# Slot records 4 to 9 read first on a semaphore of their own, the later ones behind the second expert's weights

**Profiler page.** One profiled execution on the slowest core, in us unless ns is written; L12 is line 12 of the kernel. 1 busy time (PEld: TensorE's weight loads), 2 busy tenths in 40 slices (PEclk: granted clock), 3 DMA queues, 4 the chain that ended last, 5 costly groups with the idle time before them and its releaser, 6 DMA issues.

```text
span 707.5 us, 14790 instructions
## 1 busy us (share of the span) xinstructions
PE 654.7 (93%) x4245; PEld 531.6 (75%) x4246; DVE 450.5 (64%) x1057; ACT 325.5 (46%) x699; POOL 218.8 (31%) x306
## 2 busy tenths in 40 slices
PE   2999999999899999999999898649999979999993
PEld 2888888888688888878888676538788767778782
DVE  5898989887338989899999855343222277273221
ACT  2777777777244444444444641422122265162120
POOL 3766576665011312221153433111111111111111
PEclk9999999999999999999999999969999998999998
DMA  6233433431300101010132232253111177140110
GB/s 164 83 100 116 129 104 94 127 99 44 120 30 31 60 30 59 30 60 31 46 91 102 82 99 100 82 197 101 44 44 44 44 259 248 64 149 30 44 45 24
DMA packets 33575, 61.01 MB, mean 86 GB/s; under 512 B 9713, under 2 KB 10865, under 8 KB 33410
## 3 DMA queue, kind: packets, MB, share of 16 engines
q1 hardware_dynamic: 29602, 50.06, 22.3%
q0 software_dynamic: 3936, 10.51, 4.6%
HBM read 47.24 MB, written 13.84 MB: 86 GB/s over the span
## 4 chain that ended last, share of the span: by engine, by line
PE 82%; DVE 5%; SPq 4%; issue 4%; ACT 2%; DMA 1%; POOL 0%; DVEq 0%; ACTq 0%; POOLq 0%
PE OE L1558 14%; PE H L1444 14%; PE HE L1558 13%; PE OUT L1454 12%; PE ring L1358 7%; PE O L1373 7%; PE S L1347 6%; PE HTP L1552 2%; PE TR L1474 2%; PE S L1340 2%; SPq L317 2%; SPq L427 1%; PE XTP L1536 1%; DMA raw<-in_w 1%; DVE wx L1207 1%
## 5 line engine op out<-in xcount | busy, mean ns | idle before, releaser
L1558 PE MATMUL OE<-wx,t_hi 128*128 (+1 forms) x320 | 105.0, 410 | 16.7 <-DVE t_lo L1226 15.6
L1558 PE MATMUL HE<-wx,x_hi 128*128 (+1 forms) x320 | 104.3, 408 | 1.2 <-DVE x_lo L1221 0.9
L504 POOL TENSOR_SCALAR prob<-prob,rinv 128x512 f32<-128x512 f32 (+2 forms) x144 | 84.4, 605 | 60.0 <-DVE rinv L857 60.0
L611 ACT ACTIVATE prob<-S,nmax 128x512 f32<-128x512 f32 (+2 forms) x144 | 77.8, 561 | 32.6 <-DVE nmax L849 32.6
L1454 PE MATMUL OUT<-wx,t_hi 128*128 128x512 f32 x288 | 90.7, 396 | 1.0 <-DVE t_lo L954 1.0
L964 DVE SCALAR_TENSOR_TENSOR dot<-x,emb_b 128x512 bf16<-128x512 f32 x120 | 90.7, 791 | 0.0
L1444 PE MATMUL H<-wx,x_hi 128*128 128x512 f32 x288 | 82.4, 409 | 2.2 <-DVE x_lo L924 1.9
L1558 PEld LDWEIGHTS OE<-wx,t_hi 128*128 128x128 f32 x320 | 58.0, 191 | 29.1 <-issue 17.8
L849 DVE TENSOR_REDUCE nmax<-S 128x1 f32<-128x512 f32 (+2 forms) x144 | 65.7, 510 | 11.1 <-PE S L1350 10.6
L1558 PEld LDWEIGHTS HE<-wx,x_hi 128*128 128x128 f32 x320 | 58.0, 190 | 18.2 <-issue 7.3
L747 ACT ACTIVATE scr<-HE 128x512 f32<-128x512 f32 x40 | 23.9, 597 | 103.0 <-PE HE L1558 102.0
(11 more groups left out here) (200 smaller groups left out, 1187.6 us busy)
## 6 DMA issues: line engine op xcount, KB each, us to landing
raw<-in_w SPq DMA_DIRECT2D x40, 512.0 KB, 4.8
k_raw<-in_kT SPq DMA_DIRECT2D x16, 288.0 KB, 3.1
x_rows<-x SPq DMA_DIRECT2D x18, 256.0 KB, 2.3
vm<-in_v_main SPq DMA_DIRECT2D x16, 256.0 KB, 2.5
wraw<-in_w_moe SPq DMA_DIRECT2D x16, 256.0 KB, 3.1
x_rows_ahead<-x SPq DMA_DIRECT2D x14, 256.0 KB, 2.1
q_raw<-in_qT SPq DMA_DIRECT2D x16, 144.0 KB, 3.0
q_raw<-in_qT SPq DMA_DIRECT2D x16, 128.0 KB, 2.7
```

Of the source, the lines that this page charges most:

```text
L504: nc.gpsimd.tensor_scalar(p, p, rinv[:, r:r + 1], 1.0, ALU.mult, ALU.mult).then_inc(norm_done, 1)
L611: nc.scalar.activation(prob[:, POFF[name]:POFF[name] + width], scores_of(name), ACT.Exp, bias=nmax[:, r:r + 1], accum_out=psum_[:, r:r + 1 ...
L1558: mm = T.matmul(to, x[:, k, :], wx[:, bass.ds(par, 1), part, chunk, :].rearrange("p o n -> p (o n)"), start=(first and n == 0), stop=(last ...
```

**Old kernel.**

| what | value |
|---|---|
| time, median of 3 (range) | 710.92 us (708.29 to 711.23) |
| profiled execution: time, span | 709.21 us, 707.5 us |
| mean granted TensorE clock | 0.973 |
| TensorE busy | 654.7 us, 93% |
| VectorE busy | 450.5 us, 64% |
| ScalarE busy | 325.5 us, 46% |
| GpSimd busy | 218.8 us, 31% |
| chain that ended last | PE 82%, DVE 5%, SPq 4%, issue 4%, ACT 2%, DMA 1% |

**Computes.**

```python
# attention: batch 4, 8 heads, 576 positions, head dimension 64, blocks of 64
scores = where(block_i >= block_j, scale * q @ k.T, -1e9)
x = softmax(scores) @ v                        # -> 2304 rows x 512
# dense layer: 512 -> 1024 -> 512
h = x @ w_in
solu = h * softmax(h)
x = (layernorm(solu) * g_ln) @ w_out
# experts: one of 8 for each row, 512 -> 1024 -> 512
logits = unit(x) @ unit(expert_emb).T / tau
expert_idx = argmax(logits, axis=1); gate_w = softmax(logits)[expert_idx]
for e in range(8):
    mask = expert_idx == e
    h = maximum(x[mask] @ w1[e], 0.0)
    out[mask] = gate_w[mask, None] * (h @ w2[e])
```

**Change tried.** The records of slots 4 to 9 are read behind the first four weight pairs of the second expert and count on `ld_rec[4]`; those of slots 10 to 27 are read behind its other four pairs and count on the new `ld_rec[5]`. VectorE's loop over slots is cut in two: slots 2 to 7, whose `index` waits for the 6 near records, and slots 8 on, whose `index` waits for the 18 far ones. The loops of the other engines stay as they are.

```diff
-AHEAD, LEAST = 2, 3
+AHEAD, LEAST, NEAR = 2, 3, 10
@@
-        ld_rec = [sem(f"slot_records_loaded{n}") for n in range(5)]
+        ld_rec = [sem(f"slot_records_loaded{n}") for n in range(6)]
@@
-        def over_slots(eng, used, slot):
-
-            with eng.Fori(AHEAD, TILES) as s:
+        def over_slots(eng, used, slot, near_slot=None):
+
+            if near_slot:
+                with eng.Fori(AHEAD, NEAR - 2) as s:
+                    near_slot(s)
+            with eng.Fori(NEAR - 2 if near_slot else AHEAD, TILES) as s:
                 slot(s)
@@
             with sp.If(orders > 1):
                 load_pairs(expert, 2, range(4))
-            for s in range(4, SCOLS):
+            for s in range(4, NEAR):
                 load_records(s, entry(sp, "row0", s, 0, RECORDS - P), ld_rec[4])
             with sp.If(orders > 1):
                 load_pairs(expert, 2, range(4, SPLITS))
+            for s in range(NEAR, SCOLS):
+                load_records(s, entry(sp, "row0", s, 0, RECORDS - P), ld_rec[5])
@@
-            def index(s):
+            def index(s, near=True):
                 dve.wait_ge(g_done, s * 16)
                 dve.wait_ge(xt_ready, s)
                 if type(s) is int:
                     dve.wait_ge(ld_rec[s], 16)
+                elif near:
+                    dve.wait_ge(ld_rec[4], 16 * (NEAR - 4))
                 else:
-                    dve.wait_ge(ld_rec[4], 16 * (SCOLS - 4))
+                    dve.wait_ge(ld_rec[5], 16 * (SCOLS - NEAR))
@@
-            def dve_slot(s, order=None, into=None):
+            def dve_slot(s, order=None, into=None, near=False):
@@
-                index(s + 2)
+                index(s + 2, near)
@@
-            def one_slot(s):
+            def one_slot(s, near=False):
                 split = entry(dve, "split", s, 0, 1)
                 with dve.If(split > 0):
                     order = entry(dve, "order", s, 1, E)
                     other = entry(dve, "spar", s, 0, 1)
-                    dve_slot(s, order, bass.ds(1 - other, 1))
+                    dve_slot(s, order, bass.ds(1 - other, 1), near)
                 with dve.If(split < 1):
-                    dve_slot(s)
-
-            over_slots(dve, used, one_slot)
+                    dve_slot(s, near=near)
+
+            over_slots(dve, used, one_slot, lambda s: one_slot(s, near=True))
```

**Effect.** New time over old: 0.9753, so faster.

The kernel after takes 692.49 us (median; 691.22 to 693.6), against 710.14 us for the kernel before (its three executions of the page before and a fourth): a ratio of 0.9753, 95% interval 0.9725 to 0.9782. The two differences are 17.65 and 13.60 us, 15.6 us in the mean.

What follows compares the result with a forecast made beforehand. It took SyncE's queue of 24 record reads (26.02 us) to bound slot 2; 14.0 us of gap plus 1.4 us of half clock, 15.4 us, less 0.5 to 1 us, took 711 us to 696.0 us, range 693.0 to 699.5.

Steps and rivals of the forecast that it cites:

- TensorE's gap of 14.0 us goes: Slot 2 of the experts: with six reads ahead, VectorE's idle time and TensorE's 14.0 us wait behind it both go.
- as forecast (452.6): Slot 2: the six reads land near 448.4 us, 4 us before VectorE asks for them at 452.6 us.
- 1.4 us more from the stretch at half clock: Slot 2, behind TensorE's gap: without the gap the 2.8 us at 0.50 of the clock goes too, worth 1.4 us.
- The 15.4 us forecast for gap and clock together: Slot 2: TensorE's gap of 14.0 us plus 1.4 us of half clock, 15.4 us off the path.
- 0.5 to 1 us taken back: Slots 2 and 3: weight pairs 4 to 7, loaded and split inside slot 2, may delay slot 3's work; 0.5 to 1 us.
- Nothing paid for the 18 far reads: SyncE's queue: 18 far reads, 19.5 us, move behind pair 7 to about 456 to 476 us; first used at slot 8, no cost.
- The rival: Slot 2: an equally long wait for weight pairs 4 to 7 replaces the records' wait, time stays 711 us; within 0.5% 0.03.
- All the rest of the span put at nothing: Elsewhere in the experts: TensorE is busy without such a gap, so the saving should reach the end.

**Why the direction was right, and why the time fell below the range.**

Slots are the groups of 128 rows in which the experts are worked. "Slots 2 and 3" is the stretch of the span from the start of VectorE's scaling of slot 1's output to that of slot 3's; "slot 11" runs in the same way from slot 10's to slot 11's, and the change does not touch it.

The main cause of the gain: SyncE's queue, not the transfers, held slot 2 of the experts, and it held it twice. It takes 26.02 us to issue 24 record reads. Behind them stood VectorE, which waited 14.92 us for the last record and made TensorE wait 14.00 us; and behind them stood the second expert's last four weight pairs, of which ScalarE must split the last before it runs the relu of slot 3. The change takes both away. With the near reads on a semaphore of their own and the weights still behind all reads, the kernel took 708.9 us against 707.75 for the kernel before (ratio 1.0012, interval 0.9989 to 1.0035): the gap in slot 2 was gone and a wait of 13.96 us for ScalarE stood in slot 3. With three of the four weight pairs moved ahead and the shared semaphore kept, it took 716.5 us (1.012), with VectorE 22.20 us idle for the records. The two parts together give 692.49 us against 710.14 (0.9753), and 694.63 against 708.23 when timed anew (0.9803).

**TensorE's gap of 14.0 us goes: right.** In the trace after, the product runs on from 454.74 to 454.97 us without a break. VectorE copies the index at 452.54 us, as forecast (452.6). The gap itself was 14.00, 11.76 and 13.98 us in three traces of the kernel before.

**1.4 us more from the stretch at half clock: right for the trace that it was read from, small for the others.** The 2.8 us after the gap had a granted clock of 0.50, which is 1.2 GHz; after the change the clock is 1.00, or 2.4 GHz, all through slots 2 and 3. The Trainium skill (TensorE: Matmul & The Clock Gate, section on the HAM clock gate) says that the array's clock has these two levels and falls to the lower one when the engine is idle; by that, the trace agrees, with 0.50 behind each of the gaps of 11.76 to 21.29 us. In the second and third trace of the kernel before the stretch at 0.50 was 5.20 and 5.00 us. The 15.4 us forecast for gap and clock together were 15.35 us of slots 2 and 3 between the first two traces, and 14.46 us in the mean of three traces before and two after. That so even a mean came out of a shorter gap and a longer stretch at half clock is in part luck.

**0.5 to 1 us taken back, as the weight pairs might hold up the work for slot 3: the size was about right, the account of the pairs was not.** TensorE's wait for the relu of slot 3, behind the split of the last pair, was 1.15 us in the second trace of the kernel after and about 0.3 us in the first, where the transposes begin at 462.46 us and, by the pace of the matmuls before them, were due at 462.16. But the prediction booked the moved pairs as a cost only, and took VectorE's wait for the whole hold. The kernel with the own semaphore and the pairs left behind the reads shows that the whole gain hangs on the move as well. A sum made for that half of the change, by the steps of the prediction, would have said 15 us and been wrong by all of it.

**Nothing paid for the 18 far reads, put behind the weights: right.** They run from 457.85 to 476.90 us; the first slot that waits for them, slot 8, goes on at its old pace (slots 4 to 10 took 88.96 us before and 89.22 us after).

**The rival, a wait for the weights as long as that for the records: not for this kernel, but real.** It is what happened, at 13.96 us, as soon as the pairs stayed behind all 24 reads.

**All the rest of the span put at nothing, so the time 696.0 us, between 693.0 and 699.5: this step failed.** Measured were 692.49 us, 3.5 us below the forecast and 0.5 us below the range. The sum took 14.9 us from the time before and put the rest of the span at nothing, since TensorE had no such gap elsewhere. But slot 11 had one of 3.33 us in the trace that the forecast was made from, and there it took 18.57 us, against 17.15 us in the trace after: 1.42 us, the largest part of the miss that a trace shows. It is not the change's doing as far as the traces show, but scatter: slot 11 took 18.57, 16.84 and 17.20 us in three traces of the kernel before, 17.15 and 16.48 us in two of the kernel after, 17.14 and 17.42 us in the two kernels with one part of the change each, and 17.73 us in the one with fourteen near reads. The other parts: the kernel before came out at 710.14 us and not at 710.92, 0.8 us; slots 2 and 3 gave 15.35 us and not 14.9, as the cost taken back hardly came in that trace, 0.4 us; and about 1 us is what the medians differ by beyond the two profiled executions (17.65 against 16.58 us), which stays open.

The second timing gave 13.60 us and 694.63 us, a time inside the range; the two differences are 15.6 us in the mean. So a range that ended 3 us below the forecast was narrow against the scatter of both timings, and that of slots 2 and 3 (40.58 to 43.46 us before) is larger than that of slot 11. The rest of the span, without slots 2, 3 and 11, lies between 645.94 and 646.96 us in all five traces of the two kernels, so there is no second effect of that size. What set the further difference between the two timings was not traced, as both are medians of executions of which only one each has a trace.

**What to carry to other kernels.**

A queue that issues in program order can hold several engines at once, and the first wait can hide the second; count everything that stands behind the long run of issues, and for each engine name the next thing that it must have. Here the near reads' own semaphore was worth nothing without a new place for the weight pairs queued behind the reads (ratio 1.0012), and three of the four pairs moved ahead without that semaphore cost 1.2%. Where a stage waits for many small reads, look at the time between their issues before their landing time, and leave in front only what is needed soon: with fourteen reads in front of the weight pairs in place of six, TensorE waited 4.04 us in the two slots concerned, against 0.3 and 1.15 us. A bound of a few microseconds on a forecast should hold the scatter of the stages that the change doesn't touch, and that of the stage that it does: one trace showed 42.58 us for it, two others 40.58 and 43.46.

**What the runs showed of the hardware.**

- A small read costs the queue more than its size tells: 1 KB, 1.8 us from issue to landing, but one every 1.08 us or so from SyncE (26.02 us for 24). Of that the issue itself is 0.33 us, and the load of its address from a table with the arithmetic on it 0.27 and 0.15 us; the rest lies between these pieces. The Trainium skill (DMA: Bandwidth & Descriptors, section "Issuing engines are not separate DMA queues") says of a sequencer's time to start a DMA that it is "usually small relative to the DMA itself". For reads this small, each with an address of its own, the trace shows otherwise: 1.08 us of the queue for each, more than half of the 1.8 us from issue to landing, and 26.02 us for 24.
  The chain of waits of the kernel before shows one round of it (start, duration, what; L427 is the issue, L317 the load of the address and its arithmetic):

```profile
444.26 0.33 SPq L427
444.64 0.27 SPq L317
444.94 0.15 SPq L317
445.35 0.33 SPq L427
```

- Waits of nearly the same length did not have the same price. In slot 11, which the change doesn't touch and in which TensorE waits for a relu that stands on ScalarE behind the split of newly loaded weights, a wait of 2.64 us left the granted clock at 1.00, and one of 2.82 us had it at 0.90 over the slot; one of 3.33 us had it at 0.82, and one of 3.37 us, in the kernel with fourteen near reads, at 0.90. In the second trace of the kernel before, whose wait there was 2.32 us, the clock was still 0.99 in the microsecond in which TensorE started again and fell after it:

```profile
577.20:579.50 2.30, 0.07 (x1) 1.00 0.92 298
579.50:580.50 1.00, 0.91 (x6) 0.99 0.95 344
580.50:581.50 1.00, 1.00 (x4) 0.50 0.44 180
```

  This is part of why slot 11 scatters by 2 us from one execution to the next. What decides it was not tried.
- The stretch at half clock (granted clock 0.50) behind the gap in slot 2 was not of one length either: 2.8 us behind a gap of 14.00 us, 5.20 us behind one of 11.76 and 5.00 us behind one of 13.98, in three traces of the kernel before.
